# Attention and two mixtures of experts: a tile of the second mixture between the two

**Profile.** The page is one execution under the profiler, slowest core; times in us unless marked ns, Lnnn a source line. Parts: engine busy times, 40 slices in busy tenths (PEclk is TensorE's granted clock), DMA queues, the critical chain, the costliest instruction groups (busy, mean ns, idle before and its releaser), DMA issues.

```text
span 903.6 us, 16352 instructions
## 1 busy us (share of the span) xinstructions
PE 862.4 (95%) x5025; PEld 709.3 (79%) x5026; DVE 575.3 (64%) x1723; ACT 403.8 (45%) x708; POOL 293.9 (33%) x459
## 2 busy tenths in 40 slices
PE   6999999999997899999999999969999999999995
PEld 5788777777776788888888888858888888888884
DVE  7777888888876576757487767536652264425643
ACT  2455645646652553535265535205551254324541
POOL 7344455345435422233133222222122121122120
PEclk7999999999999999999999999989999999999998
DMA  4334444544522854334265544306652162516100
GB/s 133 95 103 128 128 123 131 152 141 126 169 63 72 296 172 170 124 129 160 98 206 172 169 156 136 113 26 227 217 187 95 35 226 69 189 41 223 46 26 23
DMA packets 59244, 119.63 MB, mean 132 GB/s; under 512 B 11934, under 2 KB 20638, under 8 KB 59204
## 3 DMA queue, kind: packets, MB, share of 16 engines
q1 hardware_dynamic: 49620, 96.93, 33.2%
q0 software_dynamic: 9440, 22.18, 7.5%
q10 hardware_dynamic: 144, 0.04, 0.0%
HBM read 104.13 MB, written 17.99 MB: 135 GB/s over the span
## 4 chain that ended last, share of the span: by engine, by line
PE 80%; DVE 11%; DMA 3%; issue 3%; SPq 1%; POOL 1%; ACT 0%; POOLq 0%; DVEq 0%; ACTq 0%
PE ps L636 27%; PE ps L607 26%; PE ps L445 8%; PE ps L432 5%; PE ps L440 4%; DVE ps L868 3%; PE ps L450 2%; PE ps L403 2%; PE ps L415 2%; PE ps L416 1%; PE ps L404 1%; DVE kA L840 1%; DMA k_raw<-in_k 1%; DVE kA L828 1%; DVE hot L1029 1%
## 5 line engine op out<-in xcount | busy, mean ns | idle before, releaser
L1089 DVE TENSOR_TENSOR wlo<-stage,whi 128x1024 fp32r<-128x1024 f32 x136 | 160.0, 1221 | 31.8 <-ACT whi L703 30.3
L703 ACT CAST whi<-stage 128x1024 fp32r<-128x1024 f32 x136 | 133.6, 1057 | 0.0
L768 ACT ACTIVATE h_s<-ps 128x512 f32<-128x512 f32 x44 | 26.3, 598 | 219.9 <-PE ps L607 219.9
L432 PE MATMUL ps<-probT,v_s 128*65 128x448 f32 (+4 forms) x384 | 103.3, 391 | 3.5 <-POOL probT L1299 3.4
L636 PE MATMUL ps<-whi,hT_hi 128*128 128x512 f32 x352 | 99.5, 404 | 0.0
L636 PE MATMUL ps<-whi,hT_lo 128*128 128x512 f32 x352 | 99.1, 403 | 0.0
L607 PE MATMUL ps<-whi,xT_hi 128*128 128x512 f32 x352 | 94.9, 392 | 3.0 <-DVE xT_lo L1195 3.0
L607 PE MATMUL ps<-whi,xT_lo 128*128 128x512 f32 x352 | 95.2, 392 | 0.0
L636 PE MATMUL ps<-wlo,hT_hi 128*128 128x512 f32 x352 | 95.0, 392 | 0.0
L607 PE MATMUL ps<-wlo,xT_hi 128*128 128x512 f32 x352 | 94.9, 392 | 0.0
L868 DVE CUSTOM_DVE_ANT_0 ps<-ps,maskf 128x576 f32<-128x576 f32 (+4 forms) x160 | 75.3, 510 | 20.6 <-PE ps L404 19.2
(11 more groups left out here) (223 smaller groups left out, 1626.6 us busy)
## 6 DMA issues: line engine op xcount, KB each, us to landing
stage<-in_moe_w SPq DMA_DIRECT2D x128, 512.0 KB, 4.3
q_raw<-in_q SPq DMA_DIRECT2D x64, 144.0 KB, 3.0
k_raw<-in_k SPq DMA_DIRECT2D x64, 144.0 KB, 3.1
v_s<-in_v SPq DMA_DIRECT2D x32, 162.5 KB, 2.3
x<-o_rows SPq DMA_DIRECT2D x8, 512.0 KB, 3.9
kB<-cum_hl SPq DMA_DIRECT2D x64, 2.2 KB, 1.7
table<-entry POOLq DMA_INDIRECT x44, 2.5
table<-tinit SPq DMA_DIRECT2D x2, 288.0 KB
```

Source lines behind the costliest of these rows:

```text
L432: mm = pe.matmul(ps[0:D + 1, OT_AT + lo:OT_AT + hi], v_s[h % 3][:, t, :], probT[:, col:col + hi - lo], start=(t == 0), stop=(t == QT - 1 o ...
L703: act.copy(whi[b][:, c, :], stage[:, c, :]).then_inc(w_hi[c], 1)
L768: act.activation(h_s[:, 0:512], h_ps[0], ACT.Relu).then_inc(h_relu[0], 1)
L1089: dve.tensor_tensor(wlo[b][:, c, :], stage[:, c, :], whi[b][:, c, :].bitcast(F32), ALU.subtract).then_inc(w_lo[c], 1)
```

**Timings so far.**

| what | value |
|---|---|
| time, median of 3 runs (lowest to highest) | 909.58 us (907.88 to 912.26) |
| span of the profiled execution | 903.6 us |
| TensorE (PE) busy | 862.4 us, 95% |
| VectorE (DVE) busy | 575.3 us, 64% |
| ScalarE (ACT) busy | 403.8 us, 45% |
| GpSimd (POOL) busy | 293.9 us, 33% |
| chain that ended last: TensorE, VectorE, DMA, issue | 80%, 11%, 3%, 3% |
| moved by DMA | 119.63 MB, mean 132 GB/s |

**Computes.**

```python
xn = x / (np.linalg.norm(x, axis=-1, keepdims=True) + 1e-06)   # first mixture only
logits = xn @ en.T / tau          # second mixture: logits = x @ w_gate
expert_idx = np.argmax(logits, axis=1)
# gate_w: the softmax's value at expert_idx
for e in range(E):
    mask = expert_idx == e
    h = np.maximum(x[mask] @ w1[e], 0.0)
    out[mask] = gate_w[mask, None] * (h @ w2[e])
```

**Patch.** The second table gets 19 places in each partition instead of 18. The first 128 places of expert 0 in the second mixture go only to rows of the first mixture's experts 0 to 3: during the first tiles of experts 4 and 6 the running count of expert 0 is raised to 128 where it is lower (`reserve`). Places left empty hold the entry of a row of zeros. These 128 entries are read from the table during the first mixture, and their rows are gathered during its last tile. A tile of its own (`crossing_tile`) then computes them with the second mixture's expert 0, while the last rows of the first mixture are routed, counted and stored. The second mixture goes on with tile 1 of expert 0, of which there are at least two. Results of the two mixtures are kept in separate buffers ahead of their stores, and the first mixture's result in DRAM (y1) is filled with zeros during the attention, 36 stores of 128 KB.

```diff
-    NRT = TOK // P
+    NRT = TOK // P + 1
...
-    SPP = TOK // P
+    SPP = TOK // P + 1
+    CAP = P * SPP
...
+        def rest_loop(eng, m, body):
+
+            n = eng.value_load(tiles_i[m][0:1, 0:1], min_val=2, max_val=NRT)
+            with eng.Fori(1, n) as j:
+                body(j, False)
...
# SyncE, in head h of the attention
+                if 4 <= h < 4 + TOK // P:
+                    r = (h - 4) * P
+                    for side in range(2):
+                        sp.dma_start(y1[r:r + P, side * 256:(side + 1) * 256], maskf[:, 0:256]).then_inc(y1_zero, 16)
...
# TensorE: the new tile, and the order of the tiles
+            def crossing_tile():
+
+                n = tile.get()
+                weights_ready(E + 1)
+                pe.wait_ge(x_hi, n)
+                pe.wait_ge(x_lo, n)
+                for wi, (x, w) in enumerate(((xT_hi, whi), (xT_hi, wlo), (xT_lo, whi))):
+                    if wi == 2:
+                        pe.wait_ge(y_ready, tile.get(1, 1))
+                        turn_rows(y_s, yT_ps).then_inc(r_turned, 1)
+                    for c in range(DC):
+                        mm = pe.matmul(h_ps[0], x[:, c * P:(c + 1) * P], w1_sl(w[0], c, 0, 512),
+                                       start=(wi == 0 and c == 0), stop=(wi == 2 and c == DC - 1))
+                mm.then_inc(h_done[0], 1)
+                for wi, (x, w) in enumerate(((xT_hi, whi), (xT_hi, wlo), (xT_lo, whi))):
+                    if wi == 1:
+                        pe.wait_ge(rT_ready, tile.get(1, 1))
+                        pe.wait_ge(ent_done[1], tile.get(1, 1))
+                        logits(wg_s, rt_lg).then_inc(logits_done, 1)
+                    for c in range(DC):
+                        mm = pe.matmul(h_ps[1], x[:, c * P:(c + 1) * P], w1_sl(w[0], c, 512, 512),
+                                       start=(wi == 0 and c == 0), stop=(wi == 2 and c == DC - 1))
+                mm.then_inc(h_done[1], 1)
+                pe.wait_ge(h_relu[0], n)
+                turn_rows(h_s[:, 0:512], hT_ps[0]).then_inc(h_turned[0], 1)
+                pe.wait_ge(oh_done, tile.get(1, B))
+                ranks1().then_inc(rank_done, 1)
+                pe.wait_ge(h_relu[1], n)
+                turn_rows(h_s[:, 512:1024], hT_ps[1]).then_inc(h_turned[1], 1)
+                for hf in range(2):
+                    pe.wait_ge(h_hi[hf], n)
+                    for wi in range(3):
+                        if wi == 2:
+                            pe.wait_ge(h_lo[hf], n)
+                        if hf == 1 and wi == 0:
+                            pe.wait_ge(ent_done[1], tile.get(1, 2))
+                            counts(1)
+                        mm = second_layer(0, hf, wi)
+                mm.then_inc(y_done, 1)
+                tile.add()
+
+            pe.wait_ge(tiles_done, 1)
+            warm_up(WARM_UP)
+            pe.wait_ge(xg_in, 16)
+            turn_rows(xg, x_ps).then_inc(x_turned, 1)
+            with pe.Fori(0, E // 2) as ep:
+                for b in range(2):
+                    weights_ready(pe.snap(2 * ep + b + 1))
+                    tile_loop(pe, 0, pe.snap(2 * ep + b), functools.partial(tile_body, b=b, m=0), False)
+
+            crossing_tile()
+            pe.wait_ge(tiles_done, 2)
+            warm_up(WARM_UP)
+            pe.wait_ge(xg_in, tile.get(16))
+            turn_rows(xg, x_ps).then_inc(x_turned, 1)
+            rest_loop(pe, 1, functools.partial(tile_body, b=0, m=1))
...
# ScalarE
+            def crossing_tile():
+
+                n = tile.get()
+                route_turned(tile.get(1, 1), yT_ps)
+                act.wait_ge(h_done[0], n)
+                act.activation(h_s[:, 0:512], h_ps[0], ACT.Relu).then_inc(h_relu[0], 1)
+                split_hi(1, 0, E + 2)
+                act.wait_ge(h_done[1], n)
+                act.activation(h_s[:, 512:1024], h_ps[1], ACT.Relu).then_inc(h_relu[1], 1)
+                route_exp(tile.get(1, B))
+                act.wait_ge(h_turned[0], n)
+                act.copy(hT_hi[:, 0:512], hT_ps[0]).then_inc(h_hi[0], 1)
+                act.wait_ge(h_turned[1], n)
+                act.copy(hT_hi[:, 512:1024], hT_ps[1]).then_inc(h_hi[1], 1)
+                for c in range(1, CH):
+                    split_hi(1, c, E + 2)
+                tile.add()
+
...
# VectorE
-            def route_enter(n, n_out, ranks, ent):
+            def reserve(ep):
+
+                used = rt_rk[0:1, 0:1]
+                link(dve.tensor_tensor(room[:], used, floors[0:1, bass.ds(ep, 1)], ALU.max))
+                link(dve.tensor_tensor(room[:], room[:], used, ALU.subtract))
+                link(dve.tensor_tensor(scum[1][0:1, 0:1], scum[1][0:1, 0:1], room[:], ALU.add))
+
+            def route_enter(n, n_out, ranks, ent, ep=None):
 
                 lo, g = 0, 1
                 dve.wait_ge(ent_out, n_out)
@@ -963,6 +1049,8 @@
                 dve.scalar_tensor_tensor(out=ent[:, :, 3], in0=rank_f[:, lo:lo + g], scalar=float(SPP),
                                          in1=part_f[:, lo:lo + g], op0=ALU.mult, op1=ALU.add)
                 link(dve.tensor_tensor(scum[1][:], scum[1][:], oh[:, 0, :], ALU.add))
+                if ep is not None:
+                    reserve(ep)
                 dve.sem_inc(ent_done[1], 1)
...
                 dve.memset(vals[:, :, 2:3], 1.0)
                 dve.memset(least[:, 1:E], 1)
...
+            def keep_y(m, n):
+                dve.wait_ge(y_done, n)
+                dve.wait_ge(y_out, tile.get(16, 16 + 16 * m))
+                dve.tensor_copy(y_at[m][:], ent_cur[:, 1:2])
+                dve.tensor_scalar(y_of[m][:], y_ps, ent_cur[:, 2:3].bitcast(F32), None, ALU.mult).then_inc(y_ready, 1)
...
+            def crossing_tile():
+
+                n = tile.get()
+                take_entry()
+                route_choose(n, one_rt)
+                split_lo(1, 0, E + 2)
+                route_enter(tile.get(1, B), tile.get(16, 16), one_rk, one_ent)
+                low_half(0, n)
+                low_half(1, n)
+                count_tiles(1)
+                for c in range(1, 3):
+                    split_lo(1, c, E + 2)
+                keep_y(1, n)
+                for c in range(3, 6):
+                    split_lo(1, c, E + 2)
+                tile.add()
...
+            crossing_tile()
+            dve.wait_ge(x_hi, tile.get())
+            x_low()
+            for c in range(6, CH):
+                split_lo(1, c, E + 2)
+            rest_loop(dve, 1, functools.partial(tile_body, b=0, m=1))
...
# GpSimd
+            def first_column(ep):
+
+                pool.wait_ge(ent_out, tile.get(16, -16))
+                hold(pool)
+                pool.dma_start(ent_first[:], tab[1][0:CAP, :].rearrange("(p s) c -> p s c", p=P)[:, 0, :]).then_inc(column_in, 16)
+                pool.wait_ge(column_in, pool.snap(ep * 16))
+                hold(pool)
+
+            def expert(m, ep, b):
+                load_table(pool, m, 1 - b, 2 * ep + 1 if b == 0 else pool.snap((2 * ep + 2) % E), tab_in[1 - b])
+                if m == 0 and b == 1:
+                    first_column(ep)
+                tile_loop(pool, m, pool.snap(2 * ep + b), functools.partial(tile_body, m=m, b=b), False)
+                pool.wait_ge(tab_in[1 - b], pool.snap((ep + 1) * 16 + m * (16 * E // 2)))
+                hold(pool)
+
...
+            with pool.Fori(1, E // 2) as ep:
+                for b in range(2):
+                    expert(0, ep, b)
+
+            pool.wait_ge(y_out, tile.get(16, -16))
+            hold(pool)
+            rows_of(1, ent_first[:], tile.get())
+            for late in range(2):
+                store_y(0, tile.get(1, late))
+                store_entries(tile.get(1, late))
+            store_entries(tile.get(1, 2))
+            tile.add()
+
+            pool.wait_ge(ent_out, tile.get(16, 16))
+            pool.wait_ge(tab_in[0], 16 * E // 2)
+            hold(pool)
+            load_table(pool, 1, 0, 0, cross_tab_in)
+            load_table(pool, 1, 1, 1, tab_in[1])
+            pool.wait_ge(y_out, tile.get(16))
+            hold(pool)
+            pool.wait_ge(tiles_done, 2)
+            pool.wait_ge(cross_tab_in, 16)
+            rest_loop(pool, 1, functools.partial(tile_body, m=1, b=0))
+            pool.wait_ge(tab_in[1], 16 * E // 2 + 16)
+            load_table(pool, 1, 0, 2, tab_in[0])
+            tile_loop(pool, 1, 1, functools.partial(tile_body, m=1, b=1), False)
```

More of the change, by code:

```diff
@@ L52, in attention_moe_moe @@
     y1 = nc.dram_tensor("y1", (TOK + 1, DM), F32, kind="Internal").ap()
-    tab = [nc.dram_tensor(f"table{m}", (E * TOK, 4), I32, kind="Internal").ap() for m in range(2)]
+    tab = [nc.dram_tensor(f"table{m}", (E * CAP, 4), I32, kind="Internal").ap() for m in range(2)]
     with ExitStack() as ctx:
@@ L585, in _ @@
             tile = Counter(pe, "pe_tile", 1)
[L586 to L590, removed]
-                turn_rows(xg, x_ps).then_inc(x_turned, 1)
[L592 to L642, removed]
```

(163 more changed lines are left out.)

223 lines of the change are left out of this document (63 added, 160 removed).

**After the run.** New time over old: 1.0116, so slower.

The changed kernel takes 917.42 us (median of 5 runs, 917.13 to 925.87) against 910.75 us before (5 runs, 907.88 to 912.26): 1.0116 times the time of before, 95% interval 1.0089 to 1.0143. It is slower by about 10.6 us, where 8.1 us less was predicted. The number of expert tiles has not changed: the profile after has 1056 products in the first layers and 1056 in the second, 44 tiles of 24 each, as before.

A forecast was written before the change was run, and what follows sets the result against it. The prediction took TensorE to be held up at the border between the mixtures by a serial chain, a 19.43 us gap. A 9.1 us gain less 1 us of costs took 909.6 to 901.5 us, range 898.5 to 914.2.

The forecast's parts named there:

- The zeros: 4.7 MB stored during attention; with column loads and three more VectorE links in four tiles, guessed at 1 us together.
- the column loads: Loads on GpSimd's path, part of the 1 us guessed together for zeros, column loads and VectorE links.
- the extra VectorE steps: Three more VectorE links in four tiles, part of the 1 us guessed together with zeros and column loads.
- The mechanism at the border: Between the mixtures: one tile runs beside the routing chain; second tile begins after 22.8 us instead of 31.9.
- the last update of the running counts: Last scum update at the border, expected about 9.5 us into the crossing tile instead of 6.9.
- the 9.1 forecast: Gain in us at the border, from the second tile beginning after 22.8 us instead of 31.9.
- The way to the other side: Second mixture's expert 0: over 128 tokens from experts 4 to 7 force a third tile, 12.4 us more, 913.9; one in five.

**Why the prediction was wrong.**

**The main cause: an allocation moved every tile to a slower pace.** The prediction took a tile to last as long as before and counted only the border. But the change also adds small tiles and longer tables to the on-chip memory, and these shift the stationary operands (xT, hT) from 192 to 32 bytes, modulo 256, past the moving ones (the weights). 24 products then take 5.60 us instead of 5.50, and a tile lasts 12.62 us instead of 12.44 in the second mixture and 13.98 instead of 13.83 in the first, 44 tiles in all. Three tests show it. 32 unused bytes put between the two operands in the kernel before, with no other change, made it 1.0112 times as long, with layers of 5.60 us. Products alone, at 33 distances, took 5.45 us for 24 at 0 modulo 256, 5.51 at 192 and 5.59 to 5.61 elsewhere. And the changed kernel with the old distance put back took 909.59 us in place of 917.42, 1.0015 times the kernel before in place of 1.0116: 9.2 us, nearly all of the loss (7.5 us by the length of the 44 tiles in the traces, which is within the interval). The Trainium skill gives, in "SBUF — State Buffer", section "Who interferes with whom", the moving operand and the weight load ports of their own, which are independent; no run here shows the ports, but the two streams are not independent in time: by their distance 24 products take up to 0.16 us more. Its section "Operand start alignment" says of its rule that it is about legality, not speed; here the speed depends on the distance, and not on either start.

**The zeros were under-priced.** They, the column loads and the extra VectorE steps were given 1 us together. The 36 stores of zeros alone, added to the kernel before, cost 4.0 us (1.0044, interval 1.0022 to 1.0065): SyncE issues a head's two stores, 0.43 us each, ahead of the loads of q and k on which the attention then waits, and its last copy came at 277.5 us instead of 275.3. How much slower transfers add was not separated. Issued together in head 30, behind the last of these loads, they cost 3.4 us less. The column loads and the VectorE steps did cost next to nothing: with the old distance put back, a tile of the first mixture took 13.84 us, against 13.83 before.

**The mechanism at the border was right, its size was not.** The prediction had the crossing tile run beside the routing chain, the last update of the running counts 9.5 us into it, and the second tile start after 22.8 us instead of 31.9. It started after 26.9, where the profile of before has 32.1. The last update came at 9.3 us (598.03 to 607.35). What was mis-sized here is what follows: 13.3 us from there to the second tile were forecast, and 17.6 passed. The table of entries took 3.0 us to load beside weight loads, where it took 1.75 before, and VectorE kept the crossing tile's result only when an empty store had landed (617.64 to 619.96), then split three chunks of weights before it came to the next rows, 3 us after they could have had it. Moving that store alone gave nothing, since VectorE then freed the weight buffer in time for the next weights to meet the gather, 6.1 us instead of 3.5; with the splits held back as well, and the old distance, the second tile started after 24.1 us instead of 26.9; the median was 2.3 us lower, inside the noise.

**The clock had no term, and its share is open.** The change halved the warm-up products at the border to 56. They ended at 615.5 us, almost no product ran for the next 4 us, then the granted clock fell to 0.50, the lower of its two levels (1.2 GHz), up to 630.2 us, and the first layer of the second tile took 8.41 us instead of 5.60. But the old border loses as much in most executions: the first layer behind it took 7.26 to 8.62 us in five of seven profiles, and 5.76 us in the one that the prediction was made from. Counted from the first mixture's last product to the third tile of the second, where both kernels have the same pace, the old border took 44.6 us in that profile and 46.0 to 46.4 in three others, the new one 41.8. So the border gave back 2.7 to 4.6 us of the 9.1 forecast, clock included.

**The third tile of expert 0 did not come.** The way to the other side that the prediction named, over 128 of expert 0's tokens from experts 4 to 7, is not what happened: 44 tiles ran before and after, so the loss is not the one that the prediction had warned of. The range, 898.5 to 914.2 us, was too short for a loss from outside the border.

Put together: 9.2 us for the distance, 4.0 us for the zeros and 1.1 us for the span's end, after the last product, which is 9.2 us long in every profile with the old border and 10.3 to 10.8 with the new one, for a reason that was not traced. The measured 10.6 us then leave 3.7 us given back at the border, which agrees with the traces. Each of these terms is known to 2 or 3 us. With the distance at 0 modulo 256, the zeros in head 30, the empty store early, the weight splits late and 104 warm-up products (not shown to gain anything by themselves), the change is worth having: 898.86 us, 0.9901 of the kernel before (0.9876 to 0.9925).

**What to carry to other kernels.**

A new buffer, even one of 32 bytes, can change the pace of TensorE in the whole kernel through where the others land: compare the time of one unchanged group of products in both traces before you look for a cause in the changed stage, and keep, or choose, the distance between the stationary and the moving operand (0 modulo 256 was best here, for products of this shape). Where a wait is taken away, ask which transfers start earlier by it and what they meet. Stores with no deadline belong behind the loads that share their queue and that an engine waits for. And before a difference at one place is put down to a change, look at the same place in other executions of the old kernel: here the clock behind the border differed between them by as much.

**What the runs showed of the hardware.**

- fp32 replicated products of 128 x 128 by 128 x 512, back to back with their weight loads, follow each other every 227, 230 or 233 ns (5.45, 5.51 and 5.60 us for 24) by the distance of their two on-chip operands modulo 256 bytes. Turning rows with a fixed 128 x 128 matrix took 1.41 us for 12 in all these kernels.
- At the granted clock 0.50, 12 of the same products filled 5.20 us; the 24 of that layer took 8.41 us, of which about the last 3 us ran at 1.00.
- The gather of 128 rows of 2 KB took 3.5 us at 89 GB/s of traffic and 6.1 us at 282 GB/s.
- An issue of a 128 KB store took SyncE 0.43 us, and the loads behind it in the queue waited for it.
